# Sixteen TensorE products with unread results behind the late steps of the first convolution

### Which function is being tuned?

```python
w = exp(weight_gen - max(weight_gen, axis=-1)); w = w / (sum(w, axis=-1) + 1e-9)
x_unf = x_pad[:, arange(S)[:, None] + arange(K)[None, :], :].reshape(B, S, K, H, group)
a = einsum('bshk,bskhg->bshg', w, x_unf).reshape(B * S, D)    # B=4, S=4096, D=192, H=8, K=7
gate = 1 / (1 + exp(-(a @ w_gate)))                           # w_gate, w_val: 192 x 1536
out = (gate * (a @ w_val)) @ w_out                            # w_out: 1536 x 192
```

### What was edited?

Behind steps 6 to 13 of the first convolution (that is, when conv_step has reached 6, 7, ... 13) TensorE makes two products each, 16 in all. Each has 128 x 128 weights and 512 moving columns, both from the first part of the high gate and value weights, in the same type as the kernel's own products. They write bank 0 of y_ps, which nobody reads before the first `down` overwrites it. TensorE waits once for the first part of w1_hi before them. All else is as it was.

```diff
+            def warm():
+
+                pe.matmul(y_ps[:, 0], w1_hi[:, 0, 0, 0:P], w1_hi[:, 0, :, 0:2 * P],
+                          start=True, stop=True, skip_group_check=True)
+
+            pe.wait_ge(w1_hi_done, 1)
+            for n in range(CONV - 8, CONV):
+                pe.wait_ge(conv_step, n)
+                for _ in range(2):
+                    warm()
             pe.wait_ge(ident_done, 1)
             turn(0, 0, 0)
             turn(0, 0, 1)
```

### What did one profiled run look like?

How to read it: one execution, slowest core, us unless ns; L and a number is a source line. 1 busy time by engine, 2 the same in 40 slices (tenths; PEclk the granted TensorE clock), 3 DMA queues, 4 the chain that set the end, 5 groups by cost and what they waited for, 6 DMA issues and landing times.

```text
span 1400.7 us, 19728 instructions
## 1 busy us (share of the span) xinstructions
PE 1351.4 (96%) x7104; PEld 1178.7 (84%) x7104; DVE 1006.4 (72%) x1397; ACT 566.8 (40%) x943; POOL 114.8 (8%) x57
## 2 busy tenths in 40 slices
PE   0998999999999999999999999999999999999998
PEld 0777888888888888888888888888888888888887
DVE  8877776767777776776777777776776777777753
ACT  2354434443434443434443434443434443434443
POOL 5302000000000000000000000000000000000000
PEclk9999999999999999999999999999999999999999
DMA  9000101101011100101101011100101101010000
GB/s 284 29 29 12 69 12 39 39 2 65 11 39 39 39 32 7 67 11 39 39 6 61 11 40 38 39 37 3 67 11 39 39 11 57 11 43 36 12 12 12
DMA packets 14310, 52.21 MB, mean 37 GB/s; under 512 B 1632, under 2 KB 4828, under 8 KB 14040
## 3 DMA queue, kind: packets, MB, share of 16 engines
q1 hardware_dynamic: 14296, 52.02, 10.6%
HBM read 39.43 MB, written 12.58 MB: 37 GB/s over the span
## 4 chain that ended last, share of the span: by engine, by line
PE 93%; DVE 5%; issue 1%; ACT 1%; DMA 0%; SPq 0%; ACTq 0%; DVEq 0%
PE up_ps L568 62%; PE y_ps L580 20%; PE y_ps L583 9%; DVE tap_x L190 2%; PE turn_ps L545 1%; DVE acc L195 1%; DVE h_lo L455 1%; DVE top L397 0%; DVE hid L451 0%; PE turn_ps L548 0%; DMA gen<-in_weight_gen_dram 0%; ACT h_hi L333 0%; ACT gen L311 0%; ACT L311 0%; ACT sig L328 0%
## 5 line engine op out<-in xcount | busy, mean ns | idle before, releaser
L451 DVE TENSOR_TENSOR hid<-up_ps,sig 128x512 f32<-128x512 f32 x384 | 265.0, 690 | 306.6 <-PE up_ps L568 181.2
L580 PE MATMUL y_ps<-w_parts,h_hi 128*128 128x384 f32 x1536 | 462.8, 357 | 0.0
L333 ACT CAST h_hi<-hid 128x512 fp32r<-128x512 f32 x384 | 238.7, 622 | 495.9 <-DVE hid L451 495.9
L583 PE MATMUL y_ps<-w_parts,h_lo 128*128 128x192 f32 x1536 | 385.5, 251 | 0.0
L328 ACT ACTIVATE sig<-up_ps 128x512 f32<-128x512 f32 x384 | 229.7, 598 | 268.1 <-PE up_ps L568 268.0
L455 DVE TENSOR_TENSOR h_lo<-hid,h_hi 128x512 fp32r<-128x512 f32 x384 | 266.9, 695 | 72.8 <-ACT h_hi L333 70.0
L568 PE MATMUL up_ps<-a_hi,w_hi 128*128 128x512 f32 x768 | 311.3, 405 | 3.0 <-DVE hid L451 1.1
L583 PEld LDWEIGHTS y_ps<-w_parts,h_lo 128*128 128x128 f32 x1536 | 292.9, 191 | 13.6
L568 PE MATMUL up_ps<-a_rem,w_hi 128*128 128x512 f32 x768 | 304.0, 396 | 0.0
L568 PE MATMUL up_ps<-a_hi,w_lo 128*128 128x512 f32 x768 | 302.7, 394 | 0.0
L568 PE MATMUL up_ps<-a_lo,w_hi 128*128 128x512 f32 x768 | 302.0, 393 | 0.0
(11 more groups left out here) (37 smaller groups left out, 321.0 us busy)
## 6 DMA issues: line engine op xcount, KB each, us to landing
x_in<-in_x_dram SPq DMA_DIRECT2D x30, 960.0 KB
out_dram<-y SPq DMA_DIRECT2D x31, 384.0 KB, 2.4
gen<-in_weight_gen_dram SPq DMA_DIRECT2D x2, 1568.0 KB, 9.8
w_raw<-in_moe_w_out_dram SPq DMA_DIRECT2D x1, 1152.0 KB, 6.9
w_raw<-in_moe_w_gate_dram SPq DMA_DIRECT2D x6, 128.0 KB, 4.6
w_raw<-in_moe_w_val_dram SPq DMA_DIRECT2D x6, 128.0 KB, 4.6
x_in<-in_x_dram SPq DMA_DIRECT2D x1, 768.0 KB
x_in<-in_x_dram SPq DMA_DIRECT2D x4, 135.0 KB
```

The costliest lines, as they stand in the source:

```text
L333: act.copy(h_hi[k % HB][:], hid[k % 2][:]).then_inc(h_hi_done, 1)
L451: dve.tensor_tensor(hid[k % 2][:], val_ps(k)[:], sig[k % 2][:], ALU.mult).then_inc(hid_done, 1)
L580: pe.matmul(y_ps[:, b, 0:2 * D], h_hi[k % HB][:, cols], w2_parts[:, j].rearrange("p a d -> p (a d)"), start=(j == 0), stop=False, skip_gro ...
L583: mm = pe.matmul(y_ps[:, b, 0:D], h_lo[k % HB][:, cols], w2_parts[:, j, 0], start=False, stop=(j == FC - 1), skip_group_check=True)
```

### How long did it take before?

| | us |
|---|---|
| time, median of 3 (lowest to highest) | 1403.29 (1401.94 to 1403.32) |
| the profiled execution: its own time | 1402.56 |
| the profiled execution: span of its trace | 1400.7 |
| TensorE (PE) busy | 1351.4 (96%) |
| TensorE weight loads (PEld), beside PE | 1178.7 (84%) |
| VectorE (DVE) busy | 1006.4 (72%) |
| ScalarE (ACT) busy | 566.8 (40%) |
| GpSimd (POOL) busy | 114.8 (8%) |
| share of TensorE in the chain that ended last | 93% |
| share of VectorE in that chain | 5% |

### What was expected?

VectorE's first convolution was taken to set the path up to the first turn, then TensorE's slow pace; an earlier hid, mostly from seven faster products (1.4 us), gave 1403.3 - 1.6 = 1401.7 us, range 1400.5 to 1403.4.

### Did it help?

New time over old: 0.9985, so close to no change.

The changed kernel takes 1400.66 us (median; 1400.10 to 1402.29) against 1403.23 us before (1400.30 to 1403.99), 22 executions of each. The ratio is 0.9985, with a 95% interval of 0.9979 to 0.9992, so the gain is about 2.1 us, between 1.1 and 2.9 (the medians are 2.6 us apart). The profiled execution took 1400.67 us, with a span of 1398.9 us (before 1402.56 and 1400.7).

The account below looks back on a forecast made before the run.

Parts of the forecast that it names:

- The main cause: Around the first turn: 16 added products bring TensorE's faster pace earlier, so products take 0.23 us each instead of 0.43.
- When the pace rises: In the first convolution: after 7.4 us of nearly gapless work from about 31.6, the faster pace comes at 39.0 or sooner.
- The delay of the transposes: At the first turn: the last pair starts at 36.72, when attn_main is written, ends at 37.57, a delay of about 0.35.
- The first hid: VectorE's multiplication at 44.06, waiting for the first value bank's products: starts 1.1 to 1.9 us earlier, say 1.6.
- The largest term: Seven products from the two on a_rem to the end of the first value bank: 7 x 0.2 = 1.4 us gained.
- What is won early is kept: VectorE's second convolution holds TensorE up 2.34 us at 77.26, but its chain moves with hid: the whole 1.6 kept.

### Why was the prediction right, and where its steps missed?

The prediction was 1401.7 us (1400.5 to 1403.4), a gain of 1.6 us within 0.2%; measured were 1400.66 us and a gain of about 2.1 us (ratio 0.9985, 0.9979 to 0.9992). The range holds it, near its lower end. The head of the program, which the forecast worked out, gave 1.2 to 1.6 us of that; some 0.6 us came from a step that it didn't have.

**The main cause, right.** In the trace of the kernel before, TensorE's products of 512 columns come 0.43 us apart (the level of 1.2 GHz) for the first 7.4 us of its work and 0.23 us apart (2.4 GHz) after that. The 16 extra products move this slow stretch into time in which TensorE waits for VectorE's first convolution. With the change the transposes behind the convolution take 0.65 us instead of 1.09, and the products after them are 0.23 us apart instead of 0.43. With the same 16 products cut from 512 to 16 columns the kernel took 1403.04 us against 1403.10 before: it is the work in them that gains, not their presence. TensorE also waits idle ahead of the transposes of the second and third tile (the second and third turn), and in some traces slow stretches follow there; with these gaps filled by further products in both kernels, neither trace has a later slow stretch, and the change alone is worth 1.48 us (1400.33 to 1398.85), close to the 1.6 forecast.

The Trainium skill, "TensorE: Matmul & The Clock Gate", section "What's actually happening", says that the array's clock is throttled by default to 1.2 GHz and that activity releases it to 2.4 GHz; the traces agree, with 0.43 and 0.23 us for a product of 512 columns. In the section "Seeing it yourself" it warns that the records of the clock can be unreliable; here too the granted clock reads 1.00 from 40 to 45 us of the kernel before, where the products are 0.43 us apart until 44.60. The pace of the products is what to read there.

```profile
40.00:45.00 5.00, 5.00 (x13) 3.49 (x12) 1.45 (x4) 1.68 (x3) 0.00 (x0) 1.00 0.21 89
```

**When the pace rises, right.** It was to be up by 39.0 us; in the changed kernel's trace it is up when the transposes start, at 37.34, some 5.4 us after the first of the nearly gapless products (31.99). From the start of the transposes it took 7.4 us in the kernel before, and 5.3 us with the products cut to 16 columns: the moment varies with the execution, and one trace doesn't give it. With only the last pair of products kept it took some 8 us from the first product (37.35) to the last slow one (45.28), so that the forecast's 7.4 us held as the longest wait was in part luck.

**The delay of the transposes, mis-sized.** The last two new products were to hold the transposes up by 0.35 us. In the changed kernel's trace it is 0.73: the transposes start 0.87 us after the end of attn_rem, the convolution's last step, instead of 0.14. The forecast let the last pair start at the moment when its step, attn_main, ended, and be through 0.85 us later. With this pair alone, and nothing queued ahead of it, the transposes start 1.14 us after attn_main's end: 0.15 until the pair starts, and 0.99 from there. With all 16 products it is 1.20 us, so queueing behind the pair before adds little. With the gaps filled as well the delay is 0.35 us, as forecast, but only because the pace rose before the last product was through. With the last pair left out, the transposes start 0.15 us after attn_rem, still at the fast pace, the first hid (VectorE's first multiplication of gate and value) starts 5.07 us after attn_rem (5.82 and 5.37 with all 16 products, 7.00 before), and the kernel took 1400.13 us.

**The first hid, nearly right.** It was to start 1.1 to 1.9 us earlier, 1.6 as the likeliest. By the clock of the two traces it is 1.77, but 0.59 of that is a load that landed earlier. Counted from the end of the convolution it is 1.18 us in this pair, and 1.59 us in the pair of kernels with filled gaps (6.96 and 5.37). The largest term, 1.4 us for seven products, was right: from the start of the first of them to the end of the seven, the trace has 3.15 us before and 1.72 after, 1.43 less, and 1.46 less in the filled pair. From the start of the transposes to these seven it saves 0.44 and 0.48 us, where 0.43 was put. The terms as forecast add to 1.4 + 0.43 - 0.35 = 1.5, a little under the 1.6 that was taken.

**What is won early is kept, right.** VectorE's second convolution holds TensorE up by 2.4 us before the second turn in both kernels, and yet the whole gain passes: from the first hid to the second turn it is 33.20 us in both, and VectorE's chain moved with that hid, as forecast.

**The step that was missing.** The forecast took the rest of the program as fixed. But TensorE is idle for 2.4 us ahead of the second and of the third turn, and behind such a gap the granted clock fell to 0.50 in some traces. Where it did, the way from the second turn to the third took 47.7 us instead of 46.1, and that from the third to the end 1277.3 instead of 1275.8, so 1.5 to 1.6 us each time. The six traces with unfilled gaps hold one or two such falls each, at either turn. Filling both gaps lowered the mean time from 1402.9 to 1400.29 without the change, which is worth 1.7 falls at 1.55 us, and from 1400.87 to 1398.90 with it, worth 1.3 falls. So of the 2.0 us between 1402.9 and 1400.87, 1.4 is the faster head and about 0.6 is that fewer executions with the change have a second fall. The 0.6 is a difference of four means taken in several comparisons, each good to 0.1 to 0.2, so it is known to within a few tenths.

The mean granted clock of each execution bears this out. The traces with one fall read 0.998 or 0.999, those with two 0.997. Of 50 timed executions of the kernel before, 22 read 0.997 (mean 1403.29 us) and 13 read 0.999 (1401.93); of the 22 of the changed kernel only 4 read 0.997 (1401.62) and 15 read 0.999 (1400.57). The rest read 0.998, which holds either kind. So a second fall is rarer with the change, and at an equal reading the two kernels are 1.4 us (0.999) and 1.7 us (0.997) apart. Why the change makes a second fall rarer stays open: it shifts the turns in time, and also shifts when the pace rises, and no run separates the two.

### What carries over to other kernels?

Where TensorE waits idle for the first inputs of a short prologue, a few products with unread results in the last microseconds move its slow start off the path: here 14 of them bring the first hid 1.9 us closer to the end of the convolution. The last ones should end before the real work is ready: the two that didn't cost 0.30 to 0.75 us of it. Look for idle gaps later in the program as well: here filling two gaps of 2.4 us was worth more than the slow start's 1.5 us (2.8 us without the change, 1.8 with it, by the medians). When a gain is a thousandth, measure it in the trace from the end of one fixed step to the start of another, and not by the difference of two traces' clocks, which here held 0.59 us from a load that happened to land earlier.

### What was not expected of the hardware?

- The granted clock fell to 0.50 after TensorE had been idle for only 2.3 to 2.5 us at a turn, in some executions and not in others of nearly the same kernel, each time for a cost of 1.5 to 1.6 us.
- Work too early didn't help: 13 products from 23.7 to 29.1 us, then 2.77 us of idle time, and the granted clock was 0.68 in the stretch from 30 to 35 us. The kernel took 1401.48 us, against 1400.13 with 9 fewer.
- The pace rose between 5.3 and 7.4 us after the first transposes in three kernels that do almost nothing on TensorE before them, and the first hid came 6.51, 6.96 and 7.00 us after the end of the convolution, so the slow start alone spreads the time by about half a microsecond.
